# Another order of the moving columns in the expert products

### What does this kernel compute?

```python
# attention: B, H, S, D = 4, 8, 768, 48
for t in range(S):
    cur = np.einsum('bhd,bhe->bhde', u[None] * kt, vt)
    y[:, :, t] = np.einsum('bhd,bhde->bhe', rt, state + cur)
    state = w[None, :, :, None] * state + np.einsum('bhd,bhe->bhde', kt, vt)
# x: 3072 tokens x 384
# four experts of 1024 hidden features, all of them for every token
for e in range(E):
    h = np.maximum(x @ w1[e], 0.0)
    out += p[:, e:e + 1] * (h @ w2[e])
# one more layer, 2048 hidden features
h = out @ w_in
g = h * np.cos(h)
return g @ w_out
```

### What was edited?

The 512 moving columns of a matmul, and the 512 columns that it writes, are taken in another order. Before, both go from 0 to 511. After, a helper cuts them into four stretches of 128 columns (512 bytes of a partition) and takes a piece from each stretch in turn: 16 columns (64 bytes) in the up products, 8 columns (32 bytes) in the down products. Columns read and columns written follow the same order, so every column still lands where it did. Weights, the number of matmuls and all other instructions stay.

```diff
+            def in_runs(ap, run):
+
+                return ap.rearrange("p (j b i) -> p b j i", j=4, i=run)
+
             def up_product(t, parity, k, col):
...
-                        last = nc.tensor.matmul(ps[:, k % 2, :], up(parity, w, i, k % FT), x[:, i, ds(col, TB)],
+                        last = nc.tensor.matmul(in_runs(ps[:, k % 2, :], 16), up(parity, w, i, k % FT),
+                                                in_runs(x[:, i, ds(col, TB)], 16),
                                                 start=i == 0 and n == 0, stop=i == KT - 1 and n == 2)
...
-                        last = nc.tensor.matmul(ps_acc[half][:, m, :], down(parity, w, ft, m), h[k % HB][:, :],
+                        last = nc.tensor.matmul(in_runs(ps_acc[half][:, m, :], 8), down(parity, w, ft, m),
+                                                in_runs(h[k % HB][:, :], 8),
                                                 start=ft == 0 and n == 0, stop=ft == FT - 1 and n == 2)
```

### What did one profiled run look like?

One profiled execution on the slowest core, in us unless ns is written; L12 is line 12 of the kernel. 1 busy time (PEld: TensorE's weight loads), 2 busy tenths in 40 slices (PEclk: granted clock), 3 DMA queues, 4 the chain that ended last, 5 costly groups with the idle time before them and its releaser, 6 DMA issues.

```text
span 1391.7 us, 25779 instructions
## 1 busy us (share of the span) xinstructions
PE 1362.7 (98%) x9558; PEld 1136.8 (82%) x9558; DVE 839.1 (60%) x1115; ACT 568.5 (41%) x1043; POOL 397.7 (29%) x303
## 2 busy tenths in 40 slices
PE   7999979999999999999999999999999999999998
PEld 5899868888888888888888888888878888888886
DVE  7799954534433333443333334434799899899887
ACT  4566652211111111112112111122577777777775
POOL 7688862101101101101001011011254344344333
PEclk9899999999999999999999999999999999999999
DMA  5566631110111101101101101111001000000011
GB/s 208 206 251 244 242 127 46 38 38 16 38 46 37 39 15 38 38 15 41 42 15 38 38 15 38 38 23 57 3 8 37 0 23 23 0 23 0 23 46 68
DMA packets 24120, 79.38 MB, mean 57 GB/s; under 512 B 3984, under 2 KB 4112, under 8 KB 21008
## 3 DMA queue, kind: packets, MB, share of 16 engines
q1 hardware_dynamic: 23936, 78.88, 16.8%
q10 hardware_dynamic: 144, 0.00, 0.0%
HBM read 69.38 MB, written 4.77 MB: 53 GB/s over the span
## 4 chain that ended last, share of the span: by engine, by line
PE 74%; issue 11%; POOL 7%; DVE 4%; DMA 3%; ACT 1%; POOLq 0%; SPq 0%; DVEq 0%; ACTq 0%
PE ps L1040 34%; PE ps L1050 33%; POOL h_lo L441 3%; DMA rk<-rk_groups 3%; PE ps L949 2%; POOL r_sc L386 2%; PE ps L988 2%; POOL w_split L405 1%; DVE h_ang L864 1%; DVE h_ang L868 1%; PE ps L1017 1%; PE ps L1009 1%; DVE ang_tmp L861 1%; PE ps L977 0%; DVE h_ang L857 0%
## 5 line engine op out<-in xcount | busy, mean ns | idle before, releaser
L1040 PE MATMUL ps<-x_hi,w_split 128*128 (+1 forms) x1728 | 581.0, 391 | 4.6 <-DVE x_lo L772 2.7
L1050 PE MATMUL ps<-h_hi,w_split 128*128 128x512 f32 x1728 | 580.4, 390 | 3.8 <-POOL h_lo L441 3.5
L787 DVE SCALAR_TENSOR_TENSOR h_lo<-ps,h_hi 128x512 fp32r<-128x512 f32 x192 | 132.8, 692 | 472.7 <-ACT h_hi L579 472.7
L1050 PEld LDWEIGHTS ps<-h_hi,w_split 128*128 128x128 f32 x1728 | 324.4, 188 | 76.6 <-POOL h_lo L441 9.2
L1040 PEld LDWEIGHTS ps<-x_hi,w_split 128*128 128x128 f32 x1728 | 326.0, 189 | 73.2 <-issue 2.9
L579 ACT ACTIVATE h_hi<-ps 128x512 fp32r<-128x512 f32 x192 | 114.9, 598 | 621.5 <-PE ps L1040 621.5
L1040 PE MATMUL ps<-x_lo,w_split 128*128 (+1 forms) x864 | 337.4, 391 | 0.0
L1050 PE MATMUL ps<-h_lo,w_split 128*128 128x512 f32 x864 | 336.3, 389 | 0.0
L405 POOL TENSOR_TENSOR w_split<-w_raw,w_split 128x512 f32 (+1 forms) x72 | 103.3, 1438 | 689.8 <-ACT w_split L532 689.7
L441 POOL TENSOR_TENSOR h_lo<-h_ang,h_hi 128x512 fp32r<-128x512 f32 x96 | 127.5, 1328 | 257.2 <-ACT h_hi L603 257.2
L1040 PEld LDWEIGHTS ps<-x_lo,w_split 128*128 128x128 f32 x864 | 162.9, 189 | 33.9
(11 more groups left out here) (75 smaller groups left out, 969.0 us busy)
## 6 DMA issues: line engine op xcount, KB each, us to landing
rk<-rk_groups SPq DMA_DIRECT2D x24, 1280.0 KB, 5.5
p_bc<-p_rows SPq DMA_DIRECT2D x48, 256.0 KB, 3.3
w_raw<-w_up SPq DMA_DIRECT2D x12, 768.0 KB, 5.0
w_raw<-w_dn SPq DMA_DIRECT2D x12, 768.0 KB, 5.4
vv<-v_groups SPq DMA_DIRECT2D x24, 256.0 KB, 4.7
out<-acc SPq DMA_DIRECT2D x5, 768.0 KB, 3.8
x_lo<-y_sb SPq DMA_DIRECT2D x36, 96.0 KB, 3.8
x_lo<-y_sb SPq DMA_DIRECT2D x12, 64.0 KB, 3.4
```

Source lines behind the costliest of these rows:

```text
L787: nc.vector.scalar_tensor_tensor(h_lo[k % HB][:, :], ps[:, k % 2, :], 0.0, h_hi[k % HB][:, :].bitcast(F32), ALU.max, ALU.subtract).then_in ...
L1040: last = nc.tensor.matmul(ps[:, k % 2, :], up(parity, w, i, k % FT), x[:, i, ds(col, TB)], start=i == 0 and n == 0, stop=i == KT - 1 and n ...
L1050: last = nc.tensor.matmul(ps_acc[half][:, m, :], down(parity, w, ft, m), h[k % HB][:, :], start=ft == 0 and n == 0, stop=ft == FT - 1 and ...
```

### How long did it take before?

| what | value |
|---|---|
| time, median of 3 runs (range) | 1391.35 us (1388.79 to 1392.34) |
| the profiled execution's own time | 1393.57 us |
| its span in the profile | 1391.7 us |
| TensorE matmul (PE) busy | 1362.7 us, 98% |
| TensorE weight load (PEld) busy | 1136.8 us, 82% |
| VectorE (DVE) busy | 839.1 us, 60% |
| ScalarE (ACT) busy | 568.5 us, 41% |
| GpSimd (POOL) busy | 397.7 us, 29% |
| mean granted TensorE clock | 0.994 of full speed |

### What was predicted before the run?

TensorE's pace was taken to bound the expert stages, about 1,170 of 1,392 us. Saving 4 ns on each of 5,184 products, 21 us, gave a predicted 1,370 us, range 1,322 to 1,398.

### What happened to the run time?

New time over old: 1.0183, so slower.

The changed kernel takes 1416.33 us (median of 4 runs, 1414.53 to 1419.32) against 1391.84 us for the kernel before, measured beside it: 24.5 us more. The ratio over the runs is 1.0183 with a 95% interval of 1.016 to 1.0205 (that of the two medians is 1.0176). The span of the profiled execution is 1415.0 us.

The account below looks back on a forecast made before the run.

Parts of the forecast that it names:

- Where the change acts: Expert stages, about 1,170 of 1,392 us: TensorE sets the time, so each ns per product is 5.2 us, or 0.37%.
- the gap: Expert products: 226.7 ns each, 544 cycles for 512 columns; the 32 extra cycles, 13.3 ns, are 69 us over 5,184 products.
- the 13.3 ns beyond 512 columns: Expert products on TensorE: 32 cycles each that are not one column per cycle; winning all of it would give 1,322 us.
- a fixed cost per matmul: One of two sources offered for the 13.3 ns per expert product; the order of columns can't touch it.
- collisions with the reads of the next weights: Other source offered for the 13.3 ns: column reads collide with weight reads beside them; short visits spread these, some are absorbed.
- absorb a third: Expert products: about a third of the 13.3 ns goes, 4 ns each; 5,184 x 4 ns = 21 us saved.
- The strongest way to slower: Each piece costs a cycle to start: 13.3 ns per up, 26.7 per down product, 104 us, at 1,495 us; slower 0.23.
- the 104 us: Cost of a start cycle per piece, 32 in an up and 64 in a down product, over 2,592 products each.

### Why was the prediction wrong?

**The main cause.** Reading the moving columns from SBUF in pieces slows the stream of matmuls itself: an up matmul takes 233.6 ns from its start to the next, a down matmul 230.9, in place of 226.7 in both. With the reads alone in the new order and the writes straight (in ascending order), the kernel took 1419.25 us, 1.0187 of before; with the writes alone in the new order 1393.04 us, 0.9998 of before (0.9985 to 1.0012). So the 24.5 us come from the reads, and nothing that can be seen from the writes to PSUM.

**Where the change acts: right.** The prediction had TensorE's pace as the limit in the expert stages, and each nanosecond per matmul on the path that sets the end. TensorE was busy for all of the 580 us from 420 to 1000 us both times, at the full granted clock, with 2,560 matmuls before and 2,499 after. It also had the gap the same where VectorE was busy 37% and 90%: most steps are 226.7 ns in both, though the counts (884 and 878 matmuls in 200 us) differ by a few long steps in the second. The idle time in front of the matmuls of the up and down products stayed as small as it was (4.6 and 3.1 us in the two largest groups, 4.6 and 3.8 before).

**The step that failed: what fills the 13.3 ns beyond 512 columns, and that a new order would win some of it.** The prediction offered a fixed cost per matmul or collisions with the reads of the next weights, took the second, and let the pieces absorb a third, 4 ns less for each matmul (which it calls a product). The sign was wrong: matmuls took 4.2 to 6.9 ns more. Nor is the gap fixed: with 64 weight columns in place of 128, and all else straight, the pace went from 226.7 to 230.0 ns, although the loads were shorter (134 ns, not 188). The same run speaks against a tax that grows with the weights read. That some of the gap can go at all was seen once: with the down pieces 128 bytes apart, a down product of the last layer ran its last five matmuls at 220 ns each. It did not last; the products from 1098 us on took 236.9 ns per matmul.

**What the runs show in its place.** In the straight order every matmul starts 226.7 ns after the one before, at each of the nine places of a product in the expert units. That evenness is what the change lost. In pieces the steps are uneven, from 227 to 243 ns, in a pattern that repeats, and none of them is a wait that the profile names. With the up products alone in pieces the kernel took 1413.76 us: the straight down matmuls behind them took 228 to 236 ns at the first six of nine places and only then fell back to 226.7; their mean was 229.9. So half of the change gave a ratio of 1.0157 (1.0116 to 1.0197), where the whole of it gave 1.0183, and most of what the down matmuls lose is passed on from the up products: 3.2 of their 4.2 ns are there when they read straight. With 64 weight columns the straight order was uneven too, and pieces cost nothing more (230.2 and 230.0 ns against 230.0 and 229.5). A cost that belongs to the pieces would have kept the up matmuls at 233.6 ns or above.

**The strongest way to slower: right in direction, wrong in kind and size.** The prediction priced a cycle for each piece, 104 us in all, and more for the down products with their 64 pieces than for the up products with 32. It was the other way round, 4.2 against 6.9 ns, and with pieces of 8 columns in the up products their pace was 231.2 ns, less than the 233.6 with half as many pieces. Nor is it the distance of 512 bytes: with down pieces 128 bytes apart the pace was 230.3 ns in the expert units, where 512 bytes gave 230.9, and 236.4 in the last layer, where straight down matmuls between up products in pieces took 229.9.

**The range** ended at 1,398 us, although a slower kernel had a chance of 0.23. Its only price was the 104 us; a loss of a few nanoseconds per matmul had no place in the sum.

**Rules for patterns.** The Trainium skill (PSUM — Partial Sum Buffer, Specifications) says that any non-contiguous pattern slows matmuls significantly. The run with the writes alone in pieces of 16 and 8 columns shows no such thing, 226.7 ns as before; the measurement decides. The Trainium skill (Advanced Engine Details and Errata, SBUF Cachelines) has 16-byte lines, and full speed where accesses hit the same line. Pieces of 64 and 32 bytes hold four and two whole lines each, so by that rule the reads should lose nothing against the straight order; here the matmuls took 6.9 and 4.2 ns longer.

**What stays open.** The loss depends on the stream that came before and on the width of the weights beside it. In the straight order the weights' address does not matter (all straight with weights 256 bytes further on: 226.7 ns). That fits reads of moving columns and of the next weights that get in each other's way in time; it was not shown directly, since the runs with narrow weights also write fewer output partitions, and no run was without weight loads. Which path the two would share isn't shown, nor what the down products would lose by their own pieces if the up products read straight.

### What carries over to other kernels?

Where matmuls follow each other without a wait, look at the distance between their starts, to the nanosecond: an even pace that repeats is worth keeping, and a read pattern that looks free by its count of columns can break it for its own matmuls and for their neighbours. A gap between the pace and the column count is no reserve until a run has moved it and kept it there. When a product's columns must be permuted, try it first in what is written to PSUM (1.0 of the time here, with pieces of 8 and 16 columns) and not in what is read (1.019).

### What did the runs show of the hardware that was not expected?

- Fewer weight columns made the matmuls slower: 230.0 ns with 64 columns, 226.7 with 128, at the same 512 moving columns and the same granted clock of 1.00. The matmuls with 64 also wrote half the output partitions.
- Steps can be shorter than the even pace of 226.7 ns. With down pieces 128 bytes apart the first step of the down products in the expert units was 222.6 ns on average, but steps of 236.6 ns stood beside it, and the mean of nine was 230.3. In the last layer of that run one down product had a mean of 222.6 ns and another 223.7, with steps of 219 to 221 ns.
- The same instructions can run in more than one rhythm: in that run the down products took 230.3 ns in the expert units and 236.9 from 1098 us to the end. Its four times lay 13 us apart (1414.02 to 1427.13), where those of the changed kernel lay within 5.
